# Attention's product with v: three pieces a step, or one in the step's fourth part

### What does this kernel compute?

```python
scores = scale * np.matmul(q, k.transpose(0, 1, 3, 2))
thresh = np.max(scores, axis=-1, keepdims=True) - tau
scores = np.where(scores >= thresh, scores, -1000000000.0)
scores = scores - np.max(scores, axis=-1, keepdims=True)
attn = np.exp(scores)
attn = attn / (np.sum(attn, axis=-1, keepdims=True) + 1e-09)
return np.matmul(attn, v).astype(np.float32)
...
x = _moe_ref(x=x, **moe_kwargs)
return _moe2_ref(x=x, **moe2_kwargs)
```

### Which lines change?

On TensorE, all five key chunks of a head's product with v are issued in part 3 (`range(CH)` has the five chunks); nothing of the product is left in part 4 or in part 0 of the next step. The turning back, `out_T`, moves from part 1 to part 0 of the next step. On ScalarE, `out_copy` of a head moves from part 0 of the next step to the end of part 4, behind that part's exponential.

```diff
                     turn(g - LAG, batch_at(i, 2) if k == 2 else None)
                     if k == 0:
-                        values(i - 2, (4,))
-                    if k == 1:
                         out_T(i - 2)
                     if k == 2:
                         turn_rest(i - 1)
                     if k == 3:
-                        values(i - 1, (0, 1))
-                    if k == 4:
-                        values(i - 1, (2, 3))
+                        values(i - 1, range(CH))
...
                     exp_(g)
-                    if k == 0:
-                        out_copy(i - 2)
                     if k == 1:
                         o_copy(i - 2)
                     if k == 3:
                         k_hi(i + 2)
                     if k == 4:
+                        out_copy(i - 1)
                         squares(i)
```

### What did one profiled run look like?

How to read it: one execution, slowest core, us unless ns; L and a number is a source line. 1 busy time by engine, 2 the same in 40 slices (tenths; PEclk the granted TensorE clock), 3 DMA queues, 4 the chain that set the end, 5 groups by cost and what they waited for, 6 DMA issues and landing times. The chain is left out here.

```text
span 1174.4 us, 18334 instructions
## 1 busy us (share of the span) xinstructions
PE 1099.0 (94%) x5875; PEld 867.0 (74%) x5876; DVE 636.4 (54%) x1222; ACT 560.4 (48%) x997; POOL 522.3 (44%) x496
## 2 busy tenths in 40 slices
PE   4989999889999689999999999799999999999997
PEld 3766677666776468888888887578788788788896
DVE  5876988887887222212212221565655555565654
ACT  4775678677777122222222221654445444444444
POOL 7555566676563253754476445123123222213121
PEclk8998999999999789999999999899999999999999
DMA  3465223234221365778767785100010000000000
GB/s 106 139 206 190 70 80 99 56 106 135 70 70 34 130 248 209 233 278 301 250 238 280 256 297 189 45 9 28 1 45 19 9 36 27 9 36 19 1 37 19
DMA packets 59937, 135.34 MB, mean 115 GB/s; under 512 B 24280, under 2 KB 28120, under 8 KB 57056
## 3 DMA queue, kind: packets, MB, share of 16 engines
q0 software_dynamic: 14496, 84.94, 20.7%
q1 hardware_dynamic: 45376, 49.58, 14.1%
HBM read 76.83 MB, written 19.92 MB: 82 GB/s over the span
## 5 line engine op out<-in xcount | busy, mean ns | idle before, releaser
L1364 POOL TENSOR_TENSOR gl<-rc,gh 128x512 fp32r<-128x512 f32 (+1 forms) x80 | 92.9, 1183 | 300.4 <-ACT gh L1492 300.4
L984 POOL TENSOR_TENSOR ring<-raw,ring 128x1024 f32 (+1 forms) x64 | 151.1, 2393 | 46.2 <-DMA ring<-raw 46.1
L560 DVE TENSOR_REDUCE nmx<-sc_ps 128x1 f32<-128x576 f32 x160 | 120.4, 752 | 54.9 <-PE sc_ps L326 53.8
L446 ACT ACTIVATE ering<-sc_ps,nmx 128x576 f32<-128x576 f32 x160 | 118.0, 738 | 31.0 <-DVE nmx L560 30.5
L325 PE MATMUL sc_ps<-khl,qhh 128*128 128x288 f32 x320 | 109.7, 357 | 21.8 <-POOL khl L771 12.2
L1542 DVE TENSOR_SCALAR rc<-c_h 128x512 f32<-128x512 f32 (+1 forms) x80 | 51.0, 638 | 137.3 <-ACT ea L1479 135.8
L1395 PE MATMUL c_h<-c_xT,ring 128*128 128x512 f32 (+2 forms) x320 | 120.7, 377 | 3.1 <-DVE c_xT L1516 3.1
L457 ACT ACTIVATE pT<-t_ps 128x512 f32<-128x512 f32 (+1 forms) x160 | 90.2, 564 | 67.8 <-PE t_ps L343 56.3
L1396 PE MATMUL c_h<-c_xT,ring 128*128 128x512 f32 (+2 forms) x320 | 120.9, 378 | 0.0
L1397 PE MATMUL c_h<-c_xT,ring 128*128 128x512 f32 (+2 forms) x320 | 119.6, 374 | 0.0
L375 PE MATMUL o_ps<-pT,v 128*64 128x320 f32 (+1 forms) x640 | 109.6, 457 | 9.4 <-DMA v<-in_v_dram 8.6
(11 more groups left out here) (199 smaller groups left out, 2378.5 us busy)
## 6 DMA issues: line engine op xcount, KB each, us to landing
ring<-raw POOLq DMA_DIRECT2D x16, 2048.0 KB, 10.8
raw<-in_moe_w_dram POOLq DMA_DIRECT2D x14, 2048.0 KB, 9.7
q_in<-in_q_dram SPq DMA_DIRECT2D x64, 144.0 KB, 2.8
k_in<-in_k_dram SPq DMA_DIRECT2D x64, 144.0 KB
xs<-rows_in SPq DMA_DIRECT2D x25, 256.0 KB, 3.9
slots_out<-ys SPq DMA_DIRECT2D x25, 256.0 KB, 4.5
v<-in_v_dram SPq DMA_DIRECT2D x32, 128.0 KB
first<-in_moe_w_dram SPq DMA_DIRECT2D x2, 2048.0 KB, 11.2
```

What stands on the lines that cost most here:

```text
L446: nc.scalar.activation(flat(ering[g % 2]), halves(sc_ps[g % NS]), ACT.Exp, bias=nmx[:, g % 4:g % 4 + 1]).then_inc(s_e, 1)
L560: nc.vector.reduce_max(nmx[:, at:at + 1], halves(sc_ps[g % NS]), AX_XY, negate=True).then_inc(s_max, 1)
L984: ins = nc.gpsimd.tensor_tensor(ring[:, bass.ds(side, 1), 2 * u + 1, w].rearrange("p o w -> p (o w)"), raw[u][:, w], ring[:, bass.ds(side, ...
```

### What were the times without the change?

| what | before |
|---|---|
| median of three executions | 1176.11 us (1173.7 to 1177.4) |
| span of the profiled execution (no other time is listed for it) | 1174.4 us |
| TensorE matmuls, busy | 1099.0 us, 94% of the span |
| VectorE, busy | 636.4 us, 54% |
| ScalarE, busy | 560.4 us, 48% |
| from 20 to 300 us: TensorE / VectorE / ScalarE busy | 257.50 / 230.80 / 196.86 us of 280 |
| ScalarE's exponential of a chunk (line 446), mean | 738 ns, 160 times |
| granted TensorE clock, mean of the span | 0.973 |

### What happened to the run time?

New time over old: 1.0126, so slower.

The changed kernel took 1193.49 us (median of four runs, 1190.6 to 1196.71) against 1176.76 us before. The ratio is 1.0126, with a 95% interval of 1.0088 to 1.0164, so it is slower; the medians differ by 16.7 us.

The account below looks back on a forecast made before the run. The prediction took TensorE as mostly setting the attention's pace. Minus 21 us (blocks), plus 70 (waits), minus 30 (hidden) made plus 19 us: 1195 us, 8 times in 10 between 1160 and 1222 us.

Parts of the forecast that it names:

- The saved blocks: TensorE in the attention: two fewer entries into the 64-column products save 0.66 us a step, 21 us over 32 heads.
- The new waits: TensorE waits for ScalarE's copies behind the long block: 0.37, 0.69 and 1.14, together 2.20 us a step, 70 us.
- What is hidden: Attention steps already delayed: TensorE's earlier idle time, 0.94 us a step, credited whole against the waits, 30 us.
- The forecast's strongest case for a gain: Attention: VectorE and ScalarE catch up during the long block, 21 us stay gained, 1155 us; faster by over 0.3%: 0.25.

### Why was the prediction right?

**The main cause.** The change lost 16.7 us because gathering the product with v into one block leaves two parts of the step with scores and transposes alone, about 1 us of TensorE's work each, less than the chain of copies and exponentials on ScalarE needs. TensorE then waits for ScalarE four times a step, 1.96 us in an undisturbed step (one clear of the ends of batches and of most of the work on the experts' weights), against 0.63 us saved. The undisturbed step grew from 10.30 to 11.28 us. That two of the waits come from the order on ScalarE was shown by moving the output copy and the copy of the turned product ahead of the exponentials of their parts: the step fell to 10.36 us. In the whole time this took back only 7 of 17 us (1186.39 us). That the other two waits come from the single buffer of the transposes is read from the trace and was not tested.

**The saved blocks: right.** The forecast was 0.66 us a step for two entries into the 64-column products less; the trace has 3.01 us for the one block and 3.64 us for the three, 0.63 us a step, 20 us over 32 heads. Around each block TensorE's weight loads pause 0.17 us ahead and 0.49 us behind, while from scores to transposes no pause shows. The Trainium skill, on the page TensorEngine Tiling (Array Packing), section Tiling Modes, says that changing the tiling mode drains TensorE; the pauses of this trace agree with it, though about half of each block's 0.66 us of pauses is not lost time, as only about 0.32 us vanish with a block.

**The new waits: right in kind, a little too large.** Forecast were 0.37 us for the transposes' buffer, 0.69 us for the output copy and 1.14 us for the copy of the turned product, together 2.20. Measured were 0.39, 0.54 and 0.40 + 0.63 = 1.03 us, together 1.96 us, 63 us over 32 heads instead of 70. The 0.40 us is a second wait for the transposes' buffer, which the forecast didn't tell apart from the wait for the copy.

**What is hidden: about right in size, in part by luck.** The forecast credited all of TensorE's idle time before, 0.94 us a step, 30 us, because a delayed step would hide the new waits. From 63 us of waits, 20 saved and 16.7 measured, 26 us were hidden. They are of more than one kind. In undisturbed steps the waits less the saving are 1.33 us, yet the step grew by only 0.98, so about 0.35 us, 11 us over all, was waiting already; in the kernel before, TensorE's waits for VectorE and ScalarE in these steps come to 0.27 us a step. The nineteen other steps grew by only 0.54 us, from 11.98 to 12.52, which hides about 8 us more. How much of that is due to the work on the experts' weights is uncertain: with that work moved behind the attention in both kernels, the changed one was 24.6 us behind instead of 16.7 by the medians, but 23.2 instead of 20.6 by the profiled spans, so that 3 to 8 us were hidden there. The remaining 7 us are not assigned; the differences are of medians that are uncertain by some microseconds.

**What the forecast didn't see.** Its waits follow from all the moves together, 1.83 of the 2.20 us at the output copy and the copy of the turned product, and it didn't ask what the gathering alone costs. Yet with the turning back and the output copy left where they were before, and only the block gathered, the kernel took 1193.92 us, as long as with the whole change. The undisturbed step was then 10.92 us, so that gathering alone costs 0.62 us there and the moves 0.36, but this 0.36 was lost again in the other steps. In the same way each copy moved ahead alone shortened the undisturbed step by about half a microsecond, to 10.79 and 10.76 us, and left the total about where it was (1195.69 and 1190.16 us). What took the gains back lies in the other steps: with both copies ahead TensorE waited 11.5 us for loads of v instead of 4.0 and 26.7 us for VectorE's masks instead of 12.3, and it ran at 1.2 GHz for about 31 us of the attention instead of 17. With the weights' work out of the attention the waits for v and practically all time at 1.2 GHz were gone from the steps, in the kernel before and in the changed one. That a faster step meets these delays more fully is argued from these numbers; the copies were not moved ahead with the weights' work out of the way.

**The forecast's strongest case for a gain** was that VectorE and ScalarE would get so far ahead during the long block that the waits fell into existing delays, at 1155 us. ScalarE, for one, can't get ahead: it sat idle for 1.98 us across the end of the block, since next in its order was a copy of transposes that TensorE made only behind the block.

### What carries over to other kernels?

Work that fills the gaps of a chain between engines is worth its own cost: before gathering several small blocks into one, go through the parts that are left bare and add up what the other engine must do in each, in its program order. A copy that something waits for belongs ahead of the work that nothing waits for yet. Judge such a change by its undisturbed steps and by the disturbed ones apart, because a gain in the former can be taken back in the latter, by loads that are not there yet, by masks that come late and by a lower granted clock.

### What did the runs show of the hardware?

A small instruction of VectorE, which makes the limits from the row maxima, takes 0.23 us at the least (median 0.30 from 20 to 375 us) but took up to 2.94 us in the kernel before, beside a large one of GpSimd. VectorE, then GpSimd at the same time, timelines:

```profile
208.69 2.94 DVE L568 TENSOR_SCALAR thr<-nmx,taup 128x2 f32<-128x2 f32 x1
211.72 0.82 DVE L582 SCALAR_TENSOR_TENSOR p<-sc_ps,thr,ering 128x576 f32<-128x576 f32 x1
```

```profile
208.52 2.37 POOL L830 TENSOR_TENSOR ring<-first,ring 128x1024 fp32r<-128x1024 f32 x1
210.88 1.72 POOL L754 TENSOR_SCALAR qhh<-q_in,scq 128x576 fp32r<-128x576 f32 x1
```

The 2.94 us end 0.74 us after GpSimd's 2.37 us instruction does; the mask follows at once, and the weight loads of TensorE pause for 1.47 us ahead of the scores that wait for that mask. GpSimd's instruction is part of the work on the experts' weights: with this work moved behind the attention, the longest time of the small instruction fell to 1.41 us, and in the changed kernel from 3.33 to 1.26 us. The Trainium skill, on the page SBUF — State Buffer, section SBUF: two separate sides, says that VectorE and GpSimd share a pair of ports that one of them holds for a whole instruction, where VectorE's instruction is of a kind that needs it, while the other is blocked. The trace agrees in that the small instruction lasts beyond the large one's end; it doesn't show by itself that it was blocked rather than slowed, and that it went on for 0.74 us is not explained here.

The granted clock also went with the disturbances. From 40 to 375 us its mean was 0.97 in the kernel before and in the changed one, and 0.99 and 1.00 in the same two with the weights' work moved out of the attention. The view of busy times for the last of these (the last figures are the clock, the share of DMA and GB/s):

```profile
40.00:375.00 335.00, 301.09 (x2218) 226.67 (x2220) 256.24 (x578) 234.44 (x441) 178.72 (x217) 1.00 0.27 76
```

Its TensorE is busy for a smaller part of the stretch (301.09 us) than that of the kernel before (313.15 us) and yet ran at 2.4 GHz throughout, with waits of 0.4 to 0.6 us in nearly every step. The kernel before fell to 1.2 GHz six times between 87 and 269 us, for 20 us together; ahead of three of these falls TensorE had waited 2.27, 3.05 and 3.96 us at the product with v.
